# Expert slots: where ScalarE and VectorE make the first half of the next expert's weights

**Profile.** How to read it: one execution, slowest core, us unless ns; L and a number is a source line. 1 busy time by engine, 2 the same in 40 slices (tenths; PEclk the granted TensorE clock), 3 DMA queues, 4 the chain that set the end, 5 groups by cost and what they waited for, 6 DMA issues and landing times.

```text
span 833.5 us, 17225 instructions
## 1 busy us (share of the span) xinstructions
PE 790.6 (95%) x5117; PEld 647.1 (78%) x5118; DVE 431.5 (52%) x1137; ACT 406.7 (49%) x942; POOL 123.8 (15%) x248
## 2 busy tenths in 40 slices
PE   4999999988999999999989999999999899999994
PEld 3676776666888888878878888888899788889993
DVE  2677678687574554583276553334344243443441
ACT  5989997234444544563265544333433343334332
POOL 8343543101111110111100001000100100001001
PEclk9999999999999999999999999999999999999998
DMA  9777675661163563685174011001101100001001
GB/s 190 185 171 176 164 169 171 210 249 51 56 222 107 198 223 110 233 295 168 39 239 126 15 38 39 1 21 31 50 1 39 53 1 1 26 26 51 0 26 39
DMA packets 106209, 87.69 MB, mean 105 GB/s; under 512 B 75508, under 2 KB 77044, under 8 KB 106164
## 3 DMA queue, kind: packets, MB, share of 16 engines
q1 hardware_dynamic: 94212, 67.89, 28.1%
q0 software_dynamic: 8112, 17.57, 6.1%
q10 hardware_dynamic: 3840, 1.62, 0.8%
HBM read 71.59 MB, written 15.20 MB: 104 GB/s over the span
## 4 chain that ended last, share of the span: by engine, by line
PE 85%; ACT 4%; issue 3%; DVE 3%; POOL 2%; DMA 1%; ACTq 1%; POOLq 0%; DVEq 0%
PE ps L1619 23%; PE ps L1609 22%; PE ps L1508 13%; PE ps L1531 12%; PE ps L1520 2%; PE ps L1360 2%; PE ps L1326 2%; PE ps L1283 2%; PE ps L1306 2%; PE ps L1355 1%; PE ps L1490 1%; PE ps L1588 1%; ACT scores L696 1%; DMA x_row<-x_rows,early_rows 1%; ACT weights_hi L706 1%
## 5 line engine op out<-in xcount | busy, mean ns | idle before, releaser
L852 ACT ACTIVATE h_relu<-ps 128x384 f32<-128x384 f32 (+1 forms) x80 | 42.7, 534 | 168.9 <-DVE h_min L1255 164.8
L1609 PE MATMUL ps<-x2T_hi,weights_hi 128*128 128x384 f32 (+1 forms) x320 | 115.0, 359 | 3.7 <-issue 3.0
L1609 PE MATMUL ps<-x2T_hi,weights_lo 128*128 128x384 f32 (+1 forms) x320 | 114.6, 358 | 0.0
L1609 PE MATMUL ps<-x2T_lo,weights_hi 128*128 128x384 f32 (+1 forms) x320 | 114.2, 357 | 0.0
L1619 PE MATMUL ps<-weights_hi,elu_hi 128*128 128x512 f32 x272 | 108.1, 397 | 0.6 <-DVE weights_lo L941 0.6
L1619 PE MATMUL ps<-weights_lo,elu_hi 128*128 128x512 f32 x272 | 107.6, 395 | 0.0
L1619 PE MATMUL ps<-weights_hi,elu_lo 128*128 128x512 f32 x272 | 107.2, 394 | 0.0
L1259 DVE SCALAR_TENSOR_TENSOR h_relu<-h_min,h_relu 128x384 f32<-128x384 f32 (+1 forms) x80 | 48.9, 612 | 90.7 <-ACT h_min L853 90.7
L1255 DVE TENSOR_SCALAR h_min<-ps 128x384 f32<-128x384 f32 (+1 forms) x80 | 48.6, 608 | 77.6 <-PE ps L1609 77.6
L1262 DVE TENSOR_TENSOR elu_lo<-h_relu,elu_hi 128x384 fp32r<-128x384 f32 (+1 forms) x80 | 48.9, 611 | 50.9 <-ACT elu_hi L855 50.9
L660 POOL DMA_INDIRECT out_rows_all<-out_rows,out_rows_numbers x17 | 16.6, 975 | 373.5 <-ACT out_rows L869 371.0
(11 more groups left out here) (260 smaller groups left out, 1454.9 us busy)
## 6 DMA issues: line engine op xcount, KB each, us to landing
stage_a<-in_moe_w SPq DMA_DIRECT2D x64, 256.0 KB, 3.8
stage_b<-in_moe_w SPq DMA_DIRECT2D x48, 256.0 KB, 5.1
y_sorted<-y_row POOLq DMA_DIRECT2D x20, 256.0 KB, 2.4
x_rows<-x_tiles SPq DMA_DIRECT2D x4, 1024.0 KB
expert_raw<-in_moe_w SPq DMA_DIRECT2D x4, 1024.0 KB, 9.1
q_rows<-in_q_l SPq DMA_DIRECT2D x30, 128.0 KB, 3.0
v_windows<-in_v_l SPq DMA_DIRECT2D x15, 256.0 KB, 3.3
k_rows<-in_k_l SPq DMA_DIRECT2D x28, 128.0 KB, 2.9
```

The source lines that it names most:

```text
L852: act.activation(rl[:, f % 2, 0:w], bank(U_B[f % 2], w), ACT.Relu).then_inc(s_rl, 1)
L1609: a = pe.matmul(bank(U_B[f % 2], w), wt[:, k * F2 + f * P:k * F2 + (f + 1) * P], x[:, k, 0:w], start=(k == 0 and x is x2h[z] and wt is wh) ...
```

**Old kernel.**

| | us |
|---|---|
| median of 3 runs | 834.67 (834.33 to 835.84) |
| profiled execution, its own time | 835.37 |
| span of the profile | 833.5 |
| TensorE (PE) busy | 790.6 (95% of the span) |
| VectorE (DVE) busy | 431.5 (52%) |
| ScalarE (ACT) busy | 406.7 (49%) |
| GpSimd (POOL) busy | 123.8 (15%) |

**Reference program.**

```python
def _moe_ref(x, w_gate, w_output_gate, w1, w2):      # x: 2304 x 512, E = 8, F = 1024
    logits = x @ w_gate
    e_idx = np.argmax(logits, axis=1)
    ...                                              # gate_w: softmax value of the chosen expert
    eom = 1.0 / (1.0 + np.exp(-(x @ w_output_gate)))
    for e in range(E):
        mask = e_idx == e
        h = np.maximum(x[mask] @ w1[e], 0.0)
        ye = h @ w2[e]
        out[mask] = gate_w[mask, None] * eom[mask, e, None] * ye

def _moe2_ref(x, w_in, w_out):
    h = x @ w_in
    g = np.where(h > 0.0, h, np.exp(np.minimum(h, 0.0)) - 1.0)
    return g @ w_out
```

**Modification.** In a slot of the loop, both ScalarE and VectorE make part 0 of the next weights straight after part 1 of the weights before it (if the slot has either). It stood behind the copy of h (`slot_relu`) and of the next rows (`slot_xth`) on ScalarE, and behind the next rows' lo part (`slot_xtl`, which also hands GpSimd the row numbers for the next gather) on VectorE. Nothing is added or removed, and the first three slots, outside the loop, stay.

```diff
--- before.py
+++ after.py
@@ -794,11 +794,11 @@
                 new, more = job_after(s - 1)
                 with act.If(new):
                     split_part(more, 1)
-                slot_relu(s)
-                slot_xth(s + 1)
                 new, more = job_after(s)
                 with act.If(new):
                     split_part(more, 0)
+                slot_relu(s)
+                slot_xth(s + 1)
                 slot_hth(s)
 
             slot_xth(0)
@@ -1204,10 +1204,10 @@
                 new, more = job_after(s - 1)
                 with dve.If(new):
                     split_part(more, 1)
-                slot_xtl(s + 1)
                 new, more = job_after(s)
                 with dve.If(new):
                     split_part(more, 0)
+                slot_xtl(s + 1)
                 slot_y(s - 1)
                 slot_htl(s)
```

**Effect.** The kernel now needs 0.76% more time.

The changed kernel took 842.5 us (median of 4 runs, 841.5 to 843.22) and the kernel before, in the same comparison, 835.25 us (4 runs). The ratio is 1.0076 with a 95% interval of 1.0055 to 1.0097, so the change costs 6.3 us (4.6 to 8.1). Timed again on another chip, with ten runs, the ratio was 1.0061 (1.0037 to 1.0085), some 5.1 us (3.1 to 7.1). The forecast was 836.0 us, 838.4 at most.

The account below looks back on a forecast made before the run. TensorE was taken to bound the expert slots, working back to back from 228 to 430 us. The terms -3.6 + 5.1 gave +1.5 us, of which +1.3 was taken: 836.0 us, range 833.6 to 838.4.

Parts of the forecast that it names:

- The forecast of +1.3 us: Whole kernel: the summed terms gave +1.5 us, of which +1.3 was taken; slower had chance 0.39, faster 0.14.
- the cost of this slot: Slot making both parts: 3.3 us of waits plus about 1.8 us from the lower clock, together 5.1 us.
- the gain, 3.6 us: Around 356.64 us: removing TensorE's stop for part 0's lo pieces wins back 1.80 + 1.79, about 3.6 us.
- The two-part slot stops TensorE because the copy of h waits for the refill: Part 0 cannot end before some 368 us; TensorE wants the copy at 366.5 and waits some 2.8 us.
- half a microsecond behind it for the next rows' lo part: Slot making both parts, after the 2.8 us wait: TensorE waits about 0.5 us more for these rows.
- 1.8 us of slow clock: Behind the new stop: the lower clock was expected to cost about 1.8 us; keeping the upper level would give -1.0 us overall.
- the last four reloads issued 0.7 us earlier than before: Staging refill for part 0: last reload, before at about 363 us, estimated 0.7 us earlier; loads need 5.0 to 5.4 us.
- In other slots the copies move by a few tenths of a microsecond and TensorE does not notice: Expert slots other than the two-part one: small copy shifts, no term in the sum.
- Nor does the dense layer: Dense layer: it does not notice the change either; no term in the sum.

**Why the prediction was wrong.**

The main cause of the slowdown is the one slot that makes both a part 1 and a part 0, 16 pieces, because the expert before it has a single slot. There the copy of h, on ScalarE, queues behind all 16 pieces and the reloads of the 8 staging buffers; TensorE waits 3.8 us for it and restarts at its lower clock, 6.69 us in all. With the old order put back in that slot alone the kernel took 835.14 us against 836.26 of the kernel before (ratio 0.9991, 0.9965 to 1.0018), while the change as it is has ratios of 1.0076 and 1.0061. The forecast of +1.3 us named this cause and had the sign right. Its sum failed in three terms: it put the cost of this slot too low (5.1 us, measured 6.69), put a second stop at nothing (measured 1.71 us), and took the largest value of the gain, 3.6 us, for a fixed one (2.1 to 3.6).

1. With part 0 made early in the single-slot expert, TensorE no longer waits for the next expert's weights: right. Its wait of 1.80 us for the last lo pieces is gone from every trace with part 0 ahead of the copies in that slot.

2. The win was put at 3.6 us, stop and slow clock: too much to count on. The stop has about 2.1 us with the restart (2.05 and 2.11 in two traces of the kernel before). The slow clock behind it was 1.5 us in one of them and nothing in the other, where the 24 matmuls took 5.86 us right behind a 1.86 us stop. A drop of the clock seen once was taken for a fixed price. The win is 2.1 to 3.6 us.

3. The two-part slot stops TensorE because the copy of h waits for the refill: right in kind. The prediction put the stop at 2.8 us and half a microsecond behind it for the next rows' lo part, plus 1.8 us of slow clock, 5.1 together; measured were 6.69. The stop itself was 3.79 us. The estimate had the last four reloads issued 0.7 us earlier than before, but they follow ScalarE's pieces, and ScalarE begins part 1 only when the hi copy of transposed h is done and its flags are read: 2.1 us after the start of that copy, before and after. Counted from where the slot's h stands without a stop, the last four reloads were issued at the same point as before, 6.9 us behind it, and landed 5.1 to 5.3 us later. The last landing came at about 370.0 and the copy of h, behind one more piece, at 370.64. That is 14.6 us behind the slot's first h matmul, where the forecast has 13.1 (368 less 354.9): 0.7 us of the difference are the reloads that did not move forward, the rest lies between the last reload's issue and the end of the last piece. TensorE wanted the copy 11.9 us behind that matmul, 0.3 later than forecast. The half microsecond for the next rows' lo part did not come. The clock was the other miss: it had fallen already when TensorE restarted, so the transposes took 1.97 us in place of 1.04 as well as the 24 matmuls 7.42 in place of 5.61. With the loads halved the stop was 1.98 instead of 3.79 us. ScalarE still waited 1.2 us for loads there, against 2.7, so by an estimate (the stop less these waits) some 1 us of it is ScalarE's own 16 pieces and the rest the refill.

4. "In other slots the copies move by a few tenths of a microsecond and TensorE does not notice": wrong. The prediction counted the pieces that moved, but not the two table reads and the branch that stand with them, and run in every slot, with pieces or without: 1.99 us on VectorE. Most slots have room for that. Slot 3, where the loop starts, has not: VectorE comes late out of the first expert's lo pieces (4.81 us) and the row positions, and the lo part of the next rows starts 1.9 us later than before. The h of slot 4 waits for it: 1.71 us. With VectorE's slot 3 put back in the old order this stop was gone, and the kernel took 839.51 us, ratio 1.0043 (1.0020 to 1.0066). For the whole kernel the reads are no loss by themselves: moved alone, with the pieces left behind the copies, they gave a ratio of 0.9998 (0.9978 to 1.0019), since part 0 then began earlier and the old stop shrank by 1.1 us.

5. The sum by the traces: -2.1 to -3.6, +1.7, +6.7, and -0.4 us for a shorter gap behind the last slot, is +4.4 to +5.9 us; the two traces of the changed kernel are 4.2 to 5.8 us longer in these slots than the two of the kernel before. The comparisons gave +6.3 (4.6 to 8.1) and +5.1 us (3.1 to 7.1).

6. "Nor does the dense layer": its instructions are the same, but it took 394.0 and 393.8 us in the two traces of the changed kernel and 392.0 and 391.7 in those of the kernel before. In the longer ones TensorE's clock falls behind a stop at the loop's turn (30 matmuls 8.6 us instead of 7.0), a stop of 1.4 to 2.0 us that every trace has. It also fell with the flag reads alone moved (393.8), in a kernel that was no slower than before, and not in three other variants (391.7 to 392.4). Whether the change makes this drop more likely, and so whether it adds some 2 us there, stays open; eight traces cannot tell.

**What to carry to other kernels.**

When prefetch work is moved ahead of the work that the critical engine waits for, look for the iteration where two portions of it meet: a ring with room for one portion turns the second into a wait for loads, and everything queued behind it on that engine inherits the wait. Move the prefetch ahead only where its data have landed (here: where the slot makes one part), and leave it behind the copies elsewhere. Here that mixed order took the loss away (ratio 0.9991, 0.9965 to 1.0018) but was not measurably faster than the kernel before. Price the reads and branches that guard a conditional block as work of every iteration, and check them against the iteration with the least slack.

**What the runs showed of the hardware.**

- Whether TensorE's clock falls after a stop is not set by the stop's length alone: 1.80 us was followed by 0.50 of full speed from about 1.5 us after the restart, 1.86 us at the same place in another execution by none. In the stop of 3.6 to 3.8 us the clock fell while TensorE was still idle, in both traces of the changed kernel, and stayed at 0.50 for 5.5 us or more of work. With VectorE's slot 3 in the old order the same stop was followed by only about 3.3 us at 0.50, and the slot lost 5.69 instead of 6.69 us. The Trainium skill (TensorE: Matmul & The Clock Gate, What's actually happening) says that the monitor's window runs free and does not start anew with the kernel's work, so that the moment of a switch depends on where in it the matmuls fall; the two traces of the kernel before, with a drop in one and none in the other, fit that.
- A guarded block that is skipped is not free: two flag reads with the skip took 1.99 us on VectorE, of which each read has two pieces of 0.30 and 0.18 us, and 0.51 us lie behind the branch. The Trainium skill (Runtime: NRT & Kernel Launch, Instruction fetch mechanics) says that a taken branch out of the prefetched stretch has to wait for its target to be fetched; the 0.51 us fit that, but no run here tells it from another cause.
